# Splitting one matmul of the attention scores and issuing its first part earlier

### Which function is being tuned?

```python
scores = scale * np.matmul(q, k.transpose(0, 1, 3, 2))
mask = block_i >= block_j                       # blocks of 64
scores = np.where(mask, scores, -1000000000.0)
attn = softmax(scores); attn_out = np.matmul(attn, v)
x = attn_out reshaped to (B, S, H*D)            # B=4, S=576, H*D=512
h = relu(x @ w_in); u, v = halves of h; v_n = normalised v
gated = u * (w_spatial over positions of v_n + b_spatial)
x = gated @ w_out
out = x + relu(layer_norm(x) * g_ln @ w_ch1) @ w_ch2
```

### What does the change do?

For heads after head H (9 to 31, 23 heads), the matmul of the upper half of tile 4 (LOW rows, upper output, 512 columns) becomes two of 256 columns. The first is issued ahead of the single blocks 1 to 4, the second where the whole one stood. `scored_wide` counts one more for each such head.

```diff
+        def wide_scores(n):
+
+            return SCORES * (n + 1) + max(n - H, 0)
...
-                    sp.wait_ge(scored_wide, SCORES * (n - QS + 1))
+                    sp.wait_ge(scored_wide, wide_scores(n - QS))
...
-                    dve.wait_ge(scored_wide if t in WIDE else scored_narrow, SCORES * (n + 1))
+                    dve.wait_ge(scored_wide if t in WIDE else scored_narrow, wide_scores(n) if t in WIDE else SCORES * (n + 1))
...
                 own_turned(n - 2, 0, 1)
                 seen(n, 2, HIGH, 1, end=288).then_inc(scored_narrow, 1)
                 seen(n, 2, LOW, 0).then_inc(scored_narrow, 1)
+                seen(n, 4, LOW, 1, end=256).then_inc(scored_wide, 1)
                 own_turned(n - 2, 1, NT)
-                seen(n, 4, LOW, 1).then_inc(scored_wide, 1)
+                seen(n, 4, LOW, 1, start=256).then_inc(scored_wide, 1)
                 seen(n, 4, LOW, 0).then_inc(scored_wide, 1)
                 seen(n, 3, HIGH, 0).then_inc(scored_wide, 1)
                 seen(n, 3, HIGH, 1).then_inc(scored_wide, 1)
```

### What does the profiler show before the change?

The page is one execution under the profiler, slowest core; times in us unless marked ns, Lnnn a source line. Parts: engine busy times, 40 slices in busy tenths (PEclk is TensorE's granted clock), DMA queues, the critical chain, the costliest instruction groups (busy, mean ns, idle before and its releaser), DMA issues.

```text
span 768.9 us, 14302 instructions
## 1 busy us (share of the span) xinstructions
PE 758.6 (99%) x5163; PEld 666.5 (87%) x5163; DVE 474.2 (62%) x963; ACT 365.4 (48%) x970; POOL 388.8 (51%) x508
## 2 busy tenths in 40 slices
PE   8999999999999999999999999999999999999998
PEld 6777998779987898889888988989888898889886
DVE  6776655375544846267777666887566687444435
ACT  5886765365554656242543433444332354333331
POOL 4886855334542434223465554665545556554641
PEclk9999999999999999999999999999999999999999
DMA  7453421412224110141543211003100001300002
GB/s 240 153 182 124 149 78 48 133 53 68 68 75 132 65 48 2 42 137 55 170 141 101 69 55 56 29 1 123 55 28 2 1 0 63 103 1 1 0 1 83
DMA packets 38293, 56.40 MB, mean 73 GB/s; under 512 B 3152, under 2 KB 20560, under 8 KB 38224
## 3 DMA queue, kind: packets, MB, share of 16 engines
q1 hardware_dynamic: 38224, 55.49, 22.3%
HBM read 46.04 MB, written 9.44 MB: 72 GB/s over the span
## 4 chain that ended last, share of the span: by engine, by line
PE 94%; POOL 2%; DVE 1%; ACT 1%; issue 1%; DMA 1%; SPq 0%; POOLq 0%; ACTq 0%; DVEq 0%
PE psum L1428 25%; PE psum L1429 25%; PE psum L1427 25%; PE psum L1318 6%; PE psum L1389 4%; PE psum L1408 3%; PE psum L1413 2%; PE psum L1508 1%; POOL probs L703 1%; PE psum L1337 1%; ACT probs L817 1%; DMA qk_raw<-qk 1%; PE psum L1462 1%; PE psum L1460 1%; PE psum L1479 0%
## 5 line engine op out<-in xcount | busy, mean ns | idle before, releaser
L771 POOL TENSOR_TENSOR wp_r<-block,wp_r 128x256 fp32r<-128x256 f32 x168 | 133.8, 803 | 168.2 <-ACT wp_r L951 166.0
L1222 DVE TENSOR_TENSOR sums<-psum,sums 128x384 f32<-128x384 f32 x216 | 113.6, 554 | 105.9 <-PE psum L1429 105.1
L979 ACT ACTIVATE h_r<-sums 128x384 fp32r<-128x384 f32 x96 | 50.5, 526 | 228.9 <-PE psum L1429 119.1
L703 POOL TENSOR_SCALAR probs<-probs,row_inv 128x64 f32<-128x64 f32 (+4 forms) x160 | 87.5, 568 | 101.6 <-DVE row_inv L1058 101.6
L1429 PE MATMUL psum<-w_r,h_r 128*128 128x512 f32 x288 | 114.2, 397 | 0.0
L1428 PE MATMUL psum<-w_r,h_r 128*128 128x512 f32 x288 | 113.7, 395 | 0.0
L1427 PE MATMUL psum<-operand,wp_r 128*128 128x384 f32 x336 | 113.2, 337 | 0.2 <-DVE sums L1222 0.2
L1428 PE MATMUL psum<-operand,wp_r 128*128 128x384 f32 x336 | 113.0, 336 | 0.0
L1429 PE MATMUL psum<-operand,wp_r 128*128 128x384 f32 x336 | 112.4, 334 | 0.0
L1427 PE MATMUL psum<-w_r,h_r 128*128 128x512 f32 x288 | 111.9, 389 | 0.0
L1047 DVE TENSOR_REDUCE neg_max<-psum 64x1 f32<-64x64 f32 (+4 forms) x160 | 71.6, 486 | 49.7 <-PE psum L1318 48.9
(11 more groups left out here) (123 smaller groups left out, 1605.7 us busy)
## 6 DMA issues: line engine op xcount, KB each, us to landing
qk_raw<-qk SPq DMA_DIRECT2D x31, 576.0 KB, 4.5
block<-w_ch SPq DMA_DIRECT2D x32, 256.0 KB, 3.8
y_res<-y_scratch SPq DMA_DIRECT2D x18, 256.0 KB, 3.5
out<-y_res SPq DMA_DIRECT2D x18, 256.0 KB, 2.0
v_raw<-vN SPq DMA_DIRECT2D x16, 256.0 KB, 2.7
y_scratch<-mix_buf SPq DMA_DIRECT2D x16, 256.0 KB, 2.1
y_ring<-y_scratch SPq DMA_DIRECT2D x16, 256.0 KB, 2.7
w_raw<-w_in SPq DMA_DIRECT2D x8, 256.0 KB, 5.1
```

The source lines that it names most:

```text
L703: pool.tensor_scalar(probs[:, n % 2, c], probs[:, n % 2, c], row_inv[:, n % 2, AT[t]:AT[t] + 1], 1.0, ALU.mult, ALU.mult).then_inc(normed, 1)
L771: pool.tensor_tensor(wp_lo[:, n % WP], w1[i % BLOCKS][:, WEIGHT[j]], wp_hi[:, n % WP].bitcast(F32), ALU.subtract).then_inc(wp_lo_done, 1)
L1222: dve.tensor_tensor(dst, product_bank(i, j), other, ALU.add).then_inc(c_summed, 1)
```

### How fast was the old version?

| | before |
|---|---|
| median of 3 runs | 770.31 us |
| the profiled execution | 770.7 us |
| its span | 768.9 us |
| TensorE matmul, busy | 758.6 us (99%), 5163 instructions |
| VectorE, ScalarE, GpSimd, busy | 62%, 48%, 51% |
| share of TensorE in the chain that ended last | 94% |
| score matmuls (L1318), busy | 64.2 us, 704 instructions, mean 397 ns |
| granted clock of TensorE | 9 tenths or more in all 40 slices |

### What was expected?

The prediction took TensorE, 99% busy, to bound the kernel, with one quarter ending the block of scores. Filling its idle time was to save 22 x 0.2 = 4.4 us, giving 765.9 us, range 763.3 to 769.0.

### Did it help?

The edit saved 0.65% of the run time.

The changed kernel takes 765.41 us (median of 4 runs, 765.30 to 766.50), the kernel before beside it 770.70 us (770.19 to 771.09). The ratio is 0.9935, with a 95% interval of 0.9918 to 0.9952: faster by 0.65%, about 5.3 us. The profiled execution took 765.36 us, its span is 763.6 us.

What follows compares the result with a forecast made beforehand.

Steps and rivals of the forecast that it cites:

- TensorE bounds the stage, so a shorter score block shortens the kernel.: Block of scores: TensorE is 99% busy with no wait for another engine, so shortening the block shortens the kernel.
- The quarter was idle for 0.27 us and is the last to end.: Quarter of LOW rows, upper output: idle about 0.27 us before its 512-column matmul, and ends the block of scores.
- The gain is capped between 0.16 and 0.27 us: Score block, per head: single blocks' quarter ends next, at 208.46, against 208.62; idle time is 0.27 us; 0.2 us taken.
- the end of the quarter that had been last: LOW rows, upper output: 448 columns left after 208.24, 0.38 us, so it ends at 208.62 at the earliest.
- 22 x 0.2 = 4.4 us, 765.9 us.: Whole kernel: 0.2 us saved in each of 22 heads with single blocks among their scores, 4.4 us, giving 765.9 us.
- Attend also waits for ScalarE's copy: Before attend: the copy of the single blocks ended 0.54 us ahead of attend, so it does not hold attend back.
- The strongest way to slower: Early part's second instruction delays single blocks about 0.1 us, moving copy and attend: 22 x 0.1, 772.5 us; slower: chance 0.07.

### Why was the prediction right?

The main cause of the measured 5.3 us: one quarter of TensorE (LOW rows, upper output), which ended the score block of 22 heads, stood idle for about 0.25 us while the single blocks (the transposes of 64 columns among the scores) went through another quarter, because its next matmul was issued behind them. The score block is the stretch from a head's first score matmul to attend, the matmuls with V that follow the scores. Issued ahead of the single blocks, the first part starts 0.16 us into the score block instead of 0.41, and attend starts 1.59 us in instead of 1.85. With only the split and no earlier issue the kernel stayed at 770.72 us (before 771.26); with 64 columns early instead of 256 the gain was 0.11 us a head, the time of those columns.

- *TensorE bounds the stage, so a shorter score block shortens the kernel.* Held: 22 x 0.26 = 5.7 us saved in the score blocks, 5.3 us in the span. In two heads 0.17 us each was given back.
- *The quarter was idle for 0.27 us and is the last to end.* Held. The start moved by 0.25 us and attend by 0.26.
- *The gain is capped between 0.16 and 0.27 us, by the quarter of the single blocks, which is the next to end; I take 0.2.* The mechanism was right and the size too small: it measured 0.26 us. The term that was off is the end of the quarter that had been last, put at 208.62 by its columns. Its last instruction, the second of 192 columns, started only at 208.56, so by the pace of its columns, an estimate (0.85 us for 1,024, so 0.16 us for 192), it ended at 208.72, 0.09 us ahead of attend at 208.81. That the single blocks' quarter ends at 208.46, or 1.50 us into the score block, holds in the changed kernel too: its last instruction, of 128 columns, starts 1.39 us in and takes 0.11 us, and attend again starts 0.09 us behind that. So the cap was 208.72 less 208.46, which is the measured 0.26 us.

TensorE's matmuls, kernel before, by the timeline of 208.74 to 208.78 us:

```profile
208.56 0.32 PE L1318 MATMUL psum<-qk_raw 64*64 64x192 f32 x1
```

Kernel after, 195.46 to 195.52 us, then 195.49 to 195.50 us (the score block starts at 193.85 us and attend at 195.44 us):

```profile
195.16 0.35 PE L1322 MATMUL psum<-qk_raw 64*64 64x192 f32 x2
```

```profile
195.24 0.27 PE L1322 MATMUL psum<-qk_raw 64*64 64x128 f32 x1
```

That another quarter has become the last is seen in all 22 heads. Attend starts 0.25 us behind the start of the last 192 columns before the change (1.60 and 1.85 us), with 64 columns early (1.49 and 1.74 us) and in head 12, which has no single blocks (1.31 and 1.56 us). In the changed heads those columns also start 1.31 us in (1.28 us in one of them), yet attend starts at 1.59 us. This is read from the traces; no run changed the single blocks' quarter alone.

- *22 x 0.2 = 4.4 us, 765.9 us.* Measured 765.41. Per head I was 0.06 us too low, which is 1.3 us in 22 heads. That the total came within 0.5 us is partly luck: the 0.34 us given back and the kernel before (770.31 in its first runs, 770.70 with one more) made up for about 0.7 us of it.
- *Attend also waits for ScalarE's copy, which ended 0.54 us ahead of it, so it does not hold attend back.* Right for 256 columns as far as the traces show, and with far less room than the sentence suggests. In the three kernels where attend did wait for the copy, it started 0.21 us after the copy's end in 59 of 66 heads and 0.24 us in seven. In the changed kernel the copy ends at 195.20 and attend starts at 195.44, 0.24 us in all 22 heads, so about 0.03 us are left at most. As some heads showed 0.24 us, these traces do not fully exclude that the copy sets attend there. I had not asked whether the copy would stay where it was.
- *The strongest way to slower: the early part holds up the single blocks and with them the copy and attend.* For 256 columns it did not happen: the last single block starts 0.58 us in as before, and the copy 0.92 us in instead of 0.88. With more columns a cousin of it does. With all 512 columns early the copy started 1.32 us in, attend waited, and the kernel took 772.07 us (before 771.26). Yet the single blocks themselves started on time; the copy that waits for their signal was late. With 384 columns early the copy started at 1.10 us and the kernel took 768.04 us; with the 512 columns ahead of only the last single block, which signals, it started at 1.44 us and the kernel took 775.87 us (before 771.38). All three follow one sum: start of the early part (0.16 us, and 0.29 us in the last), plus its columns (0.85 us for 512, 0.64 us for 384), plus 0.31 us. The 0.31 us is read from the run with all 512 columns early, and it gives 1.11 and 1.45 us for the other two, as expected before they ran.

So the split is needed for a reason that the prediction did not have: a matmul issued ahead of the signalling one puts its own end before the signal. A first part of 256 columns ends about when the single blocks do, which fills almost the whole idle time and makes the copy only 0.04 us later.

The Trainium skill, page TensorE: Matmul & The Clock Gate, section "Part 3: Packing small matmuls — row/col tiling", states that matmuls of different tiles of the array run at the same time, but start and end strictly in program order. The runs here agree with the ends, as far as the start of the waiting copy shows them (1.10, 1.32 and 1.44 us, by the early part's end). They do not agree with the starts: with the first part of 256 columns issued behind single blocks 1 and 2, six instructions of single blocks stood ahead of it and it started 0.17 us in, about half of the 0.34 us at which the last of them starts. The measurement decides.

### What carries over to other kernels?

- Where small matmuls are packed into quarters of TensorE, add up each quarter's timeline and look for one that idles because its next instruction stands behind a chain for another quarter; TensorE then still shows 99% busy. Issue that instruction ahead of the chain, and expect the gain to end where the next quarter ends.
- Before moving a long matmul ahead of one whose signal another engine waits for, add its own end to the time of that signal. Cut it, so that the part ahead ends when the chain ends. Here 64, 256 and 384 columns early gained 0.11, 0.26 and 0.11 us a head, and 512 lost 0.11 us.
- A head or stage that lacks the suspected cause (here head 12) is a control that costs no run.

### What did the runs show of the hardware that was not expected?

- A signal of TensorE comes in the order of issue also across its quarters. The last single block started 0.58 us in with 256, 384 and 512 columns issued ahead of it, and ScalarE's copy, which waits for its signal, started 0.92, 1.10 and 1.32 us in. With the 512 columns ahead of the last single block alone it started 1.44 us in. Whether the block itself ends late or only its signal comes late is not shown, as the ends of matmuls are modelled in the trace.
- The start is less strict than the order of issue. In the kernel before, the wide matmul (512 columns) started 0.41 us in, while single blocks that were issued before it started until 0.58 us; with four of the single blocks' instructions fewer ahead of it, it started 0.17 us in. In both cases three of them were still to start. How many instructions can stand aside in a queue, and whether it is counted for each quarter, was not tested.
- With a part of 64 or 256 columns early, the copy started 0.92 us in instead of 0.88; with both halves behind the single blocks it stayed at 0.88. With a part early one more signal comes ahead of the single blocks' signal; that this is the 0.04 us is argued and not shown. The Trainium skill, page TensorE: Matmul & The Clock Gate, in "The cost: per-tile semaphore tail", puts each further signal at 26.3 ns, and no run here separates it.
